# Two buffers for the carried state of a chunked linear attention, and a later denominator

**Trace summary.** The page is one execution under the profiler, slowest core; times in us unless marked ns, Lnnn a source line. Parts: engine busy times, 40 slices in busy tenths (PEclk is TensorE's granted clock), DMA queues, the critical chain, the costliest instruction groups (busy, mean ns, idle before and its releaser), DMA issues.

```text
span 1198.4 us, 23774 instructions
## 1 busy us (share of the span) xinstructions
PE 1124.7 (94%) x9576; PEld 1028.8 (86%) x9576; DVE 678.1 (57%) x992; ACT 651.0 (54%) x1250; POOL 243.7 (20%) x269
## 2 busy tenths in 40 slices
PE   3657999999999999999999999999999999999998
PEld 2546988989999989999989999898888888888887
DVE  6986878888887888887887311342222222222212
ACT  6776778778788778788786345422212222122211
POOL 2001333332333333343334344000000000000000
PEclk9877999999999999999999999999999999999999
DMA  3323222122122122122120132400000000000000
GB/s 128 109 67 100 68 67 68 54 50 84 42 71 63 42 61 60 41 60 61 55 70 28 32 125 73 132 27 27 27 1 27 27 27 27 1 27 1 28 1 27
DMA packets 42092, 62.49 MB, mean 52 GB/s; under 512 B 3840, under 2 KB 35456, under 8 KB 41600
## 3 DMA queue, kind: packets, MB, share of 16 engines
q1 hardware_dynamic: 41984, 60.97, 16.5%
HBM read 46.77 MB, written 14.16 MB: 51 GB/s over the span
## 4 chain that ended last, share of the span: by engine, by line
PE 75%; DVE 10%; ACT 6%; issue 5%; DMA 2%; SPq 0%; DVEq 0%; ACTq 0%
PE bank L1557 8%; PE bank L1558 8%; PE bank L1556 8%; PE bank L1461 4%; PE bank L1463 4%; PE bank L1580 4%; PE bank L1462 4%; PE bank L1576 4%; PE bank L1578 4%; PE bank L1477 4%; PE bank L1481 4%; PE bank L1479 4%; PE bank L1385 2%; PE bank L1367 2%; PE bank L1435 1%
## 5 line engine op out<-in xcount | busy, mean ns | idle before, releaser
L1262 DVE TENSOR_TENSOR prod<-bank,silu 128x512 f32<-128x512 f32 x72 | 49.8, 691 | 291.5 <-PE bank L1558 282.3
L886 ACT ACTIVATE silu<-bank 128x512 f32<-128x512 f32 x60 | 35.9, 598 | 269.6 <-PE bank L1558 269.6
L545 POOL CAST ghi<-rg 128x384 fp32r<-128x384 f32 x128 | 83.4, 652 | 459.3 <-ACT rg L739 459.3
L547 POOL TENSOR_TENSOR glo<-rg,ghi 128x384 fp32r<-128x384 f32 x128 | 151.2, 1181 | 10.2
L1461 PE MATMUL bank<-xhi,win_hi 128*128 128x384 f32 x384 | 132.4, 345 | 5.4 <-ACT rg L736 2.9
L1477 PE MATMUL bank<-ghi,wout_hi 128*128 128x384 f32 x384 | 130.5, 340 | 0.0
L1463 PE MATMUL bank<-xhi,win_lo 128*128 128x384 f32 x384 | 129.5, 337 | 0.0
L1462 PE MATMUL bank<-xlo,win_hi 128*128 128x384 f32 x384 | 129.2, 336 | 0.0
L1481 PE MATMUL bank<-ghi,wout_lo 128*128 128x384 f32 x384 | 128.9, 336 | 0.0
L1479 PE MATMUL bank<-glo,wout_hi 128*128 128x384 f32 x384 | 128.9, 336 | 0.0
L736 ACT ACTIVATE rg<-bank 128x384 f32<-128x384 f32 x128 | 62.3, 487 | 86.9 <-PE bank L1463 86.4
(11 more groups left out here) (158 smaller groups left out, 2669.4 us busy)
## 6 DMA issues: line engine op xcount, KB each, us to landing
gates_sb<-in_gates SPq DMA_DIRECT2D x48, 192.0 KB, 2.5
qk_sb<-in_qk SPq DMA_DIRECT2D x24, 384.0 KB, 3.1
v_sb<-in_v SPq DMA_DIRECT2D x24, 192.0 KB, 2.5
xT_scratch<-yT SPq DMA_DIRECT2D x48, 96.0 KB, 2.1
xin<-xT_scratch SPq DMA_DIRECT2D x8, 576.0 KB, 4.1
y1T_scratch<-y1s SPq DMA_DIRECT2D x8, 576.0 KB, 3.4
x<-y1T_scratch SPq DMA_DIRECT2D x6, 768.0 KB, 4.4
out<-o_sb SPq DMA_DIRECT2D x5, 768.0 KB, 4.1
```

The source lines that it names most:

```text
L547: pool.tensor_tensor(glo[:, j % GR, :], rg[:, j % 2, :], ghi[:, j % GR, :].bitcast(F32), ALU.subtract)\
```

**Old kernel.**

| | before |
|---|---|
| time, median of 3 | 1200.56 us |
| the profiled execution, its own time | 1200.15 us |
| its span | 1198.4 us |
| TensorE matmul busy | 1124.7 us (94%) |
| VectorE busy | 678.1 us (57%) |
| ScalarE busy | 651.0 us (54%) |
| TensorE busy in 200 to 250, 250 to 300, 300 to 350 us | 49.18, 47.43, 49.65 us |
| VectorE busy in the same three | 41.51, 41.81, 40.96 us |
| ScalarE busy in the same three | 40.08, 40.05, 38.41 us |
| last decay and last add of the state start | 657.3 and 658.5 us |

**Reference program.**

```python
def _attn_ref(q, k, v, a_re, a_im):
    mag = np.sqrt(a_re * a_re + a_im * a_im)
    scale = np.minimum(mag, 0.999) / (mag + 1e-06)
    a_re_n, a_im_n = (a_re * scale, a_im * scale)
    for t in range(S):
        ar, ai = (a_re_n[:, :, t, :, None], a_im_n[:, :, t, :, None])
        new_re = ar * S_re - ai * S_im
        new_im = ar * S_im + ai * S_re
        kv = np.einsum('bhd,bhe->bhde', k[:, :, t], v[:, :, t])
        S_re, S_im = (new_re + kv, new_im)
        y[:, :, t] = np.einsum('bhd,bhde->bhe', q[:, :, t], S_re)

def _moe_ref(x, w_in, w_out):            # 3072 tokens, 384 -> 2048 -> 384
    h = x @ w_in
    r = np.maximum(h, 0.0)
    return (r * r) @ w_out

def _moe2_ref(x, w_gate, w_val, w_out):  # 3072 tokens, 384 -> 1536 -> 384
    g = x @ w_gate
    silu = g * (1.0 / (1.0 + np.exp(-g)))
    return (silu * (x @ w_val)) @ w_out
```

**Patch.**

`St` gets a second buffer. Chunk n reads buffer (n - 1) % 2 in its outputs, decays from that buffer into buffer n % 2, and adds into n % 2. The waits of the decay change with it, from the outputs of chunk n to those of chunk n - 1 and the previous add; the wait of the copy in a first chunk changes in the same way. In the chunks of the steady form (the fourth on), VectorE's `denominator(n + 2)` moves from before the decay to behind `rotate_end(n + 1)`. The first three chunks keep their order.

```diff
-        St = A("St", [KR, H, D])
+        St = A("St", [KR, 2, H, D])
...
                 dve.wait_ge(ev["DTev"], 2 * n)
-                dve.wait_ge(ev["pY"], n)
-                dve.tensor_tensor(St[:, :, :], St[:, :, :], bc(DT[:, NG - 1, :, 0:1], [KR, H, D]), ALU.mult)\
+                dve.wait_ge(ev["pY"], n - 1)
+                dve.wait_ge(ev["sadd"], passed(n - 1))
+                dve.tensor_tensor(St[:, n % 2, :, :], St[:, (n - 1) % 2, :, :],
+                                  bc(DT[:, NG - 1, :, 0:1], [KR, H, D]), ALU.mult)\
                     .then_inc(ev["sdec"], 1)
...
                 if first(n):
-                    dve.wait_ge(ev["pY"], n)
-                    dve.tensor_copy(St[:, :, :], new).then_inc(ev["sadd"], 1)
+                    dve.wait_ge(ev["pY"], n - 1)
+                    dve.tensor_copy(St[:, n % 2, :, :], new).then_inc(ev["sadd"], 1)
                     return
                 dve.wait_ge(ev["sdec"], decayed(n))
-                dve.tensor_tensor(St[:, :, :], new, St[:, :, :], ALU.add).then_inc(ev["sadd"], 1)
+                dve.tensor_tensor(St[:, n % 2, :, :], new, St[:, n % 2, :, :], ALU.add).then_inc(ev["sadd"], 1)
...
                 if n + 2 <= NC:
                     capped(n + 2)
-                    denominator(n + 2)
                 decay_state(n)
                 state(n)
                 if nxt:
                     rotate_end(n + 1)
+                if n + 2 <= NC:
+                    denominator(n + 2)
                 if n + 2 <= NC:
                     log_gates(n + 2)
...
                     if not first(n):
-                        ins = nc.tensor.matmul(dst, St[:, h, :], q_chunk[:, h, :, :], start=False, stop=True)
+                        ins = nc.tensor.matmul(dst, St[:, (n - 1) % 2, h, :], q_chunk[:, h, :, :], start=False, stop=True)
```

**Outcome.**

| | before | after |
|---|---|---|
| time, median of 4 runs | 1200.66 us (1200.02 to 1203.10) | 1187.85 us (1186.95 to 1188.98) |
| the profiled execution, its own time | 1200.15 us | 1186.95 us |
| its span | 1198.4 us | 1185.2 us |
| TensorE matmul busy | 1124.7 us (94%) | 1120.8 us (95%) |
| weight loads waiting for the state, whole span | 13.4 us, 13 times | 2.7 us, 2 times |

What follows compares the result with a forecast made beforehand. TensorE was taken to bound the kernel where the change acts. Of 10.2 us of waits for the carried state, 6.6 us was credited and carried to the end: 1200.6 - 6.6 = 1194.0 us, range 1190.5 to 1199.0.

Steps and rivals of the forecast that it cites:

- Where the gain sits: In the attention, the second K transposes' wait for the carried state, 10.2 us between 93 and 660 us, was TensorE's largest loss.
- none gets longer: Across the kernel, the change was to add no instruction and lengthen none.
- the decay needs no outputs: With two buffers, VectorE's decay would run before 294.4 us, in the chunk ending near 297 us, without awaiting the outputs.
- The forecast's sum for one chunk: In the chunk ending near 297 us, the add starts at 294.37 + 0.88 = 295.25 and ends about 295.8, removing the wait.
- The full size of the waits: K transposes' waits for the state: 8.3 us in eight places behind the add, 1.9 us in three behind the copy.
- I take two thirds of 10.2 us: Only 6.6 us was to arrive, since ScalarE gets no earlier and K transposes already wait 4.0 us for its output eviction.
- The way to the other side: Later denominator delays the next chunk's inverse, arctangent and phases; 0.2 us in some 20 chunks makes 1204.5 us; slower chance 0.07.

**Why the prediction was right in direction and place, and wrong in size.**

The main cause: VectorE's denominator, an instruction for the gates of a later chunk, stood in front of the decay and the add that TensorE waits for. Moved behind them alone, with one buffer, it brings the kernel to 1188.72 and 1189.26 us in two measurements (ratios 0.9906 and 0.9909), against 1187.85 us with the whole change (0.9891). The second buffer alone gives 1200.47 us, ratio 0.9992. The denominator cost both by waiting for ScalarE and by its own length: with an idle addition of the same size left in its old place, six chunks without a fall of the clock keep 1.18 of the 2.94 us gained there, and the other 1.76 us are the wait. Between the two measurements of the later denominator alone and those of the whole change 0.9 and 1.6 us are left, inside the intervals; whether the second buffer gives them is open.

- **Where the gain sits: right.** The forecast put it on the wait of the second group of K transposes for the carried state, with TensorE as the bound. The weight loads of those transposes waited 13.4 us for the state before and 2.7 us after (1.5 us in a second profile). The forecast held the wait to be gone in every chunk; in chunks 4 and 5 it stayed, since VectorE is late there without the denominator too. From the eviction of chunk 5 to that of chunk 24, the time fell from 528.69 us to 518.69 us. The last matmul, more than 500 us later, ended 11.3 us earlier, so nothing gained there was given back. The forecast's "none gets longer" did not hold: GpSimd's subtraction `glo<-rg,ghi` rose from 1181 to 1325 ns in the mean, at no cost to the end.
- **Why it would come: half right.** It was argued that "the decay needs no outputs" with two buffers. It does not, but the wait for the outputs had bound the decay once in 16 (1.7 us). Elsewhere VectorE came to it after them, held by the denominator. With one buffer and the denominator away, the decay waits for the outputs 4.8 us in four places, and in the trace that costs nothing: in three of them it is over before the state's own matmuls end, which the add needs, and in the fourth (a decay of 1.13 us) the add still ends 0.3 us before the transposes could use it. The forecast's sum for one chunk already showed this (a decay of 0.55 us against 0.88 us of matmuls) and the credit was not split.
- **The full size of the waits: a term sized a little low.** The forecast summed 10.2 us from TensorE's matmul rows, whose ends are modelled. By the weight loads, which stop at the same wait and restart first, the sum is 13.4 us. From chunk 5 on the waits fell by 8.7 us by the matmul rows (9.35 to 0.67) and by 11.4 us by the weight loads (12.29 to 0.92), and the time fell by 10.0 us, between the two. One chunk at a time it is the same: where a wait of 0.55 us by the matmuls and 0.80 us by the weight loads went, the chunk became 0.61 to 0.63 us shorter, and where 1.27 to 1.29 us and 1.53 to 1.54 us went, 1.41 to 1.46 us. So 0.1 to 0.2 us of each gap of the weight loads stays. The Trainium skill, "Perfetto Trace Analysis", in the section on the Tensor Engine instruction, states that the profiler estimates the end of a matmul and does not observe it. The trace fits this, with a gain that neither row gives; no run here observes the true end.
- **"I take two thirds of 10.2 us": the step that failed.** (Two thirds would be 6.8 us; the sum uses 6.6.) The discount supposed that TensorE would get earlier and ScalarE not, so that other waits would grow. TensorE's wait for ScalarE's eviction of the outputs went from 4.0 us to 3.9 us (3.9 to 4.4 us in the four profiles with the later denominator) instead of taking up the 3.6 us that the discount took off. ScalarE is paced by TensorE: in the attention it waited 46.5 us for the up-projection's matmuls before and 46.0 us after, so it came forward with them. Without the discount the forecast would have been 1190.4 us, still 2.5 us above the measured 1187.85. Taking the weight loads' 13.4 us less the gap that stays (13 times 0.18 us) gives 11.1 us, an estimate from these rows, and 1189.5 us.
- **The way to the other side: wrong.** A later denominator was to delay the next chunk's inverse and phases. It now starts 2.28 us after the state's matmuls begin in the chunk that was read, in place of 0.50 us, but it takes 0.55 us in place of 1.20, and the subtraction behind it, which also needs ScalarE's correction, does not get later: it starts at 3.61 us in that count before and at 3.14 us after. Chunks without a wait for the state keep their length (from 12 to 13 27.12 and 27.10 us, from 17 to 18 28.04 and 28.03 us).
- **What stays open.** 12.8 us were measured and the steady part gives 10.0. In the profiles, 1.9 us more came from the stretch between the last matmul and the end, which is 3.0 us in six of eight profiles and 4.4 and 4.9 us in two. The kernel with one buffer and the later denominator shows both (4.4 and 3.0 us), so this stretch varies from execution to execution. 1.1 us came ahead of chunk 5, where the eviction of chunk 5 falls between 151.1 and 154.3 us from profile to profile and the granted clock changes often. A further part may be the clock: the four profiles of kernels with neither the denominator nor the idle addition ahead of the add have no fall of the granted clock between 124 us and the end of the attention, and those of three kernels that keep one of them there have one, two and four, and a chunk with a fall is 1.4 to 1.8 us longer. But the kernel before has none in its one profile, and three of the seven falls stand behind a wait of 2.0 us for the rotated queries that every kernel has, so this part is argued, not shown.

**What to carry to other kernels.**

Where one engine's result releases another's, look at everything that stands in program order in front of it, before adding a buffer: work for a later step that itself waits for a third engine passes its wait on. A buffer pays only if the wait it removes is the one that ends last; list what else the next instruction needs. Price TensorE's stalls by the idle time of its weight loads less the gap that also stands where there is no wait (0.1 to 0.2 us here), and discount the sum further only for a wait that you can name and size.

**What the runs showed of the hardware.**

- **VectorE beside GpSimd.** The denominator (`t<-t` at L953, two inputs from SBUF, 128 x 384) takes 0.55 us alone, and 1.20 to 1.37 us where it was issued just behind the start of GpSimd's subtraction `glo<-rg,ghi`. Before, at 433 us:

```profile
433.56 1.00 POOL L547 TENSOR_TENSOR glo<-rg,ghi 128x384 fp32r<-128x384 f32 x1
433.66 1.31 DVE L953 TENSOR_TENSOR t<-t 128x384 f32<-128x384 f32 x1 [0.54 <-ACT t L584]
```

  Here the length is the 0.90 us left of GpSimd's span and 0.41 us more, and so it is in all twelve such denominators of the kernel before: what is left of GpSimd's span, 0.78 to 0.95 us, and 0.40 to 0.42 us more. After the change the denominator falls elsewhere, and GpSimd's subtraction rises from 1181 to 1325 ns in the mean (151.2 to 169.6 us in all), at no cost to the end. The Trainium skill, "SBUF — State Buffer", section "Who interferes with whom", states that a VectorE instruction with two inputs in SBUF contends with a GpSimd instruction that reads SBUF, for a shared port pair that is an exclusive lock. The trace agrees that the two lengthen each other; that it is the port, no run here isolates. The meeting with GpSimd made the early denominator dearer than its 0.55 us, and with the idle addition in the old place the same cost came onto the decay (1.35 us).
- **The clock behind a wait.** With the idle addition, a wait of 1.26 us at the end of a chunk, after a stretch of short matmuls and transposes, was followed by a granted clock of 1.2 GHz for some 3 us in two of three like chunks, and the chunk took 1.5 us more (29.86 and 29.82 against 28.29 us). The same wait had no such effect the third time. A second place shows the same: behind a wait of 2.0 us for the rotated queries, between the evictions of chunks 6 and 7, the clock fell in three of eight profiles. These are the kernels before and with the second buffer alone:

```profile
183.00:187.00 4.00, 3.92 (x33) 3.61 (x32) 3.93 (x6) 4.00 (x10) 1.60 (x2) 1.00 0.40 98
...
183.00:187.00 4.00, 4.00 (x25) 3.68 (x23) 3.32 (x5) 3.79 (x9) 1.49 (x2) 0.57 0.43 100
```

  (Columns: window, its length, busy time of TensorE, weight loads, VectorE, ScalarE and GpSimd, granted clock as a share of 2.4 GHz, DMA share, GB/s.) With the fall this stretch between evictions took 28.46 to 28.69 us, without it 27.11 to 27.13.
